# Weight 3 transferred ahead of raw chunk 5, and layer 1's second hidden product in the third output bank

## What was changed

Weight 3 is issued before raw chunk 5 and the v of chunk 4. The product of step 1 goes to bank 2, which is also the third output bank and holds the state sums of the first four chunks until the decay of chunk 4 has read them, so product 1 waits for that decay, product 2 for ramp 0 alone, and the first output for ramp 1. The second run of the code (`rep`) for inputs out of range follows the same banks.

```diff
@@ -41,6 +41,7 @@
 RAWS = 3
 EARLY_W = 3
 O_BANK, H_BANK, X_BANK, Z_BANK, H2_BANK = 0, 3, 4, 6, 4
+SPARE_BANK = O_BANK + 2
 WARM_UP = 21
 FILL = 2
 BOUND = 1e20
@@ -502,6 +503,9 @@
             e.tensor_tensor(w_hl[:, J % FT, 1, :], w_raw[:, J % RAWS, :], w_hl[:, J % FT, 0, :].bitcast(F32),
                             ALU.subtract).then_inc(s[lo_done(J)[0]], 1)
 
+        def hidden_bank(m):
+            return SPARE_BANK if m == 1 else H_BANK
+
         def pe_hidden(pe, j, slot, bank, x_lo=None):
             for i, (a, c) in enumerate(((0, 0), (1, 0), (0, 1))):
                 if c == 1 and x_lo is not None:
@@ -517,13 +521,15 @@
                 if t == 0:
                     name, count = lo_done(j)
                     pe.wait_ge(s[name], count)
-                if m >= 1:
-                    pe.wait_ge(s["ar"], m)
+                if m == 1 and s is sem:
+                    pe.wait_ge(s["u0"], decayed(FIRST))
+                elif m >= 2:
+                    pe.wait_ge(s["ar"], 1 if m == 2 else m)
                 x_lo = None
                 if j == 0:
                     pe.wait_ge(s["xhi"], x_split(s, 2 * t + 1))
                     x_lo = s["xlo"], x_split(s, 2 * t + 1)
-                pe_hidden(pe, j, t % 2, H_BANK, x_lo).then_inc(s["h"], 1)
+                pe_hidden(pe, j, t % 2, hidden_bank(m), x_lo).then_inc(s["h"], 1)
             else:
                 i = m - STEPS
                 t, j = divmod(i, FT)
@@ -537,6 +543,8 @@
 
         def pe_o(pe, s, m, tiles=range(KT)):
             t, j = divmod(m, FT)
+            if m == 0:
+                pe.wait_ge(s["ar"], 2)
             pe.wait_ge(s["gl"], m + 1)
             for k in tiles:
                 if j == 0 and 1 <= t <= TILES:
@@ -555,7 +563,7 @@
             act.wait_ge(s["h"], m + 1)
             if m >= 2:
                 act.wait_ge(s["gm"], m - 1)
-            act.activation(a_sb[:, m % 2, :], ps[:, H_BANK, :], ACT.Relu, bias=QUARTER, scale=0.25).then_inc(s["ar"], 1)
+            act.activation(a_sb[:, m % 2, :], ps[:, hidden_bank(m), :], ACT.Relu, bias=QUARTER, scale=0.25).then_inc(s["ar"], 1)
 
         def dve_gate(dve, s, m):
             dve.wait_ge(s["ar"], m + 1)
@@ -866,9 +874,9 @@
             sp_load_w(sp, sem, 1)
             sp_load_w(sp, sem, 2)
             sp.wait_ge(sem["ye"], 4)
+            sp_load_w(sp, sem, 3)
             sp_load_raw(sp, 5)
             sp_load_v(sp, 4)
-            sp_load_w(sp, sem, 3)
             sp_load_v(sp, 5)
             sp_load_w(sp, sem, 4)
             sp_load_raw(sp, 6)
```

## The computation

```python
for t in range(S):                                   # S = 768, 4 batches, 8 heads, head size 48
    state = alpha[:, :, t, :, None] * state + np.einsum('bhd,bhe->bhde', k[:, :, t], v[:, :, t])
    y[:, :, t] = np.einsum('bhd,bhde->bhe', q[:, :, t], state)
x = y.transpose(0, 2, 1, 3).reshape(B * S, H * D)     # 3072 x 384
h = x @ w_in                                         # layer 1: 384 -> 2048
g = np.where(h >= 1, h, np.where(h <= -1, 0, (h + 1) ** 2 / 4))
x = g @ w_out                                        # 2048 -> 384
h = x @ w_in2                                        # layer 2
out = (h * np.cos(h)) @ w_out2
```

## Baseline

| | us |
|---|---|
| median of 3 runs | 885.47 (884.46 to 885.57) |
| the profiled execution's own time | 884.09 |
| its span | 882.3 |
| TensorE busy | 870.9 (99%) |
| VectorE busy | 607.5 (69%) |
| ScalarE busy | 415.4 (47%) |

### One profiled run, no edit

The page is one execution under the profiler, slowest core; times in us unless marked ns, Lnnn a source line. Parts: engine busy times, 40 slices in busy tenths (PEclk is TensorE's granted clock), DMA queues, the critical chain, the costliest instruction groups (busy, mean ns, idle before and its releaser), DMA issues.

```text
span 882.3 us, 16059 instructions
## 1 busy us (share of the span) xinstructions
PE 870.9 (99%) x6528; PEld 712.3 (81%) x6528; DVE 607.5 (69%) x993; ACT 415.4 (47%) x739; POOL 0.8 (0%) x10
## 2 busy tenths in 40 slices
PE   9899999999999999999999999999999999999997
PEld 8677788888888888878888888888888888888886
DVE  8899987777777777745677865655656556565563
ACT  5555544344444434433455644544544544544543
POOL 0000000000000000000000000000000000000000
PEclk9999999999999999999999999999999999999999
DMA  6754332225123221201443301001001002000001
GB/s 189 217 171 147 120 114 77 63 65 180 42 77 113 78 77 51 109 2 36 152 170 102 150 0 72 36 1 72 36 1 72 36 0 72 36 1 0 36 1 39
DMA packets 31343, 66.53 MB, mean 75 GB/s; under 512 B 3232, under 2 KB 18080, under 8 KB 29728
## 3 DMA queue, kind: packets, MB, share of 16 engines
q1 hardware_dynamic: 30992, 65.39, 22.6%
q10 hardware_dynamic: 272, 0.05, 0.0%
HBM read 47.35 MB, written 18.09 MB: 74 GB/s over the span
## 4 chain that ended last, share of the span: by engine, by line
PE 95%; DVE 2%; DMA 1%; issue 1%; ACT 0%; SPq 0%; ACTq 0%; DVEq 0%
PE ps L547 45%; PE ps L510 43%; PE ps L351 2%; PE ps L440 2%; PE ps L392 1%; PE ps L425 1%; DMA w_raw<-w 1%; DVE dec_sb L300 1%; PE ps L247 0%; DVE dec_sb L313 0%; DMA raw_sb<-raw 0%; PE ps L403 0%; DVE kx_sb L309 0%; DVE g_hl L578 0%; DVE h_sb L562 0%
## 5 line engine op out<-in xcount | busy, mean ns | idle before, releaser
L547 PE MATMUL ps<-g_hl,w_hl 128*128 128x512 f32 x1728 | 428.6, 392 | 0.0
L510 PE MATMUL ps<-x_hl,w_hl 128*128 128x512 f32 x1728 | 423.6, 389 | 4.2 <-ACT a_sb L558 4.0
L510 PEld LDWEIGHTS ps<-x_hl,w_hl 128*128 128x128 f32 x1728 | 323.9, 188 | 73.5 <-issue 4.5
L547 PEld LDWEIGHTS ps<-g_hl,w_hl 128*128 128x128 f32 x1728 | 321.1, 188 | 70.5 <-DVE g_hl L578 0.4
L574 ACT ACTIVATE g_hl<-g_sb 128x512 fp32r<-128x512 f32 x192 | 120.5, 628 | 154.3 <-DVE g_sb L567 150.0
L578 DVE TENSOR_TENSOR g_hl<-g_sb,g_hl 128x512 fp32r<-128x512 f32 x192 | 131.9, 687 | 58.5 <-ACT g_hl L574 58.4
L591 DVE TENSOR_SCALAR a_sb<-h_sb 128x512 f32<-128x512 f32 x96 | 40.9, 426 | 140.1 <-ACT h_sb L585 140.1
L585 ACT ACTIVATE h_sb<-ps,bias 128x512 f32<-128x512 f32 x96 | 66.1, 688 | 120.6 <-PE ps L510 120.6
L599 ACT ACTIVATE h_sb<-a_sb 128x512 f32<-128x512 f32 x96 | 60.7, 632 | 66.3 <-DVE a_sb L594 66.3
L558 ACT ACTIVATE a_sb<-ps,bias 128x512 f32<-128x512 f32 x96 | 65.8, 686 | 42.9 <-PE ps L510 42.4
L562 DVE SCALAR_TENSOR_TENSOR h_sb<-a_sb 128x512 f32<-128x512 f32 x96 | 65.8, 686 | 21.5 <-ACT a_sb L558 21.5
(11 more groups left out here) (68 smaller groups left out, 303.5 us busy)
## 6 DMA issues: line engine op xcount, KB each, us to landing
w_raw<-w SPq DMA_DIRECT2D x32, 384.0 KB, 3.6
raw_sb<-raw SPq DMA_DIRECT2D x22, 448.0 KB, 4.5
x_dram<-o_hl SPq DMA_DIRECT2D x6, 1536.0 KB, 5.9
x_hl<-x_dram SPq DMA_DIRECT2D x6, 1536.0 KB, 6.4
raw_sb<-raw SPq DMA_DIRECT2D x22, 228.4 KB, 3.2
v_sb<-v_in SPq DMA_DIRECT2D x24, 192.0 KB, 3.4
out<-o_hl SPq DMA_DIRECT2D x17, 256.0 KB, 2.1
x_dram<-y_sb SPq DMA_DIRECT2D x40, 96.0 KB, 2.1
```

What stands on the lines that cost most here:

```text
L510: mm = pe.matmul(ps[:, bank, :], w_hl[:, j, a, k * P:(k + 1) * P], x_hl[:, slot, c, k, :], start=k == 0 and i == 0, stop=k == KT - 1 and i ...
L547: mm = pe.matmul(ps[:, O_BANK + k, :], w_hl[:, j, a, DM + k * P:DM + (k + 1) * P], g_hl[:, m % 3, c, :], start=j == 0 and i == 0, stop=j = ...
```

## Forecast, written ahead of the run

The prediction took TensorE as the limit (870.9 us busy), with only 4.0 us of waits for layer 1's first evacuation to win. It summed 885.47 - 1.3 = 884.2 us, 8 in 10 between 883.2 and 885.5.

## Measured

About level: a run takes 0.23% less time than it did.

| | before | after |
|---|---|---|
| median, 20 executions each | 884.81 us (883.51 to 886.33) | 882.94 us (881.98 to 883.65) |
| the profiled execution's own time | 884.09 us | 882.88 us |
| its span | 882.3 us | 881.1 us |
| TensorE busy | 870.9 us | 871.0 us |

The ratio after to before is 0.9977, with a 95% interval of 0.9971 to 0.9984: 1.9 us between the medians, where the two profiled executions differ by 1.2 us. The executions of the changed kernel also lie closer together.

The account below looks back on a forecast made before the run.

Parts of the forecast that it names:

- The long wait of TensorE ahead of product 2 (2.94 us) closes, but returns later in the layer.: Layer 1, before product 2: the 2.94 us gap closes; 1.6 of 2.9 us returns as waits at products 3 to 5.
- What counts is how far VectorE moves: 1.3 us.: VectorE, layer 1: low part of g starts at 37.8 instead of 39.13, so product 5 comes 1.3 us earlier.
- Nothing is given back behind product 5.: TensorE behind product 5: it is full there, so the 1.3 us gained earlier stays.
- Raw chunk 5, now behind weight 3, could land too late and hold up ScalarE.: ScalarE ahead of g: first half lands as late as 39.6, everything after 1.8 us back, 887.3 us; called unlikely.
- So the sum is 885.47 - 1.3.: Whole kernel: 885.47 us before, less the 1.3 us by which product 5 comes earlier, gives 884.2 us.

## Review

### Why the prediction was right in its mechanism and wrong in its size

The forecast was 884.2 us, a gain of 1.3 us, with a range from 883.2. Measured were 882.94 us, 1.9 us under the 884.81 us of before (ratio 0.9977, interval 0.9971 to 0.9984).

**The main cause.** The gain comes from the order of the transfers: with weight 3 issued ahead of raw chunk 5 and nothing else changed, the kernel took 883.08 us against 885.17 us before (ratio 0.998, interval 0.9971 to 0.9989), as much as with both parts within the intervals. It acts in two ways. Issued earlier, weight 3 has landed when ScalarE gets to it, so VectorE's queue at the start of layer 1 begins its long full stretch 1.50 us earlier, and product 5, the last TensorE instruction that waits there, starts 1.50 us earlier in the profiled executions. The same order also shortens TensorE's wait ahead of product 2, and with it goes a loss that the profiled execution of before did not have: in part of the executions, by their mean granted clocks and by the trace of a neighbouring kernel, that wait brought TensorE's clock down to half for some three microseconds.

**Step by step:**

- *The long wait of TensorE ahead of product 2 (2.94 us) closes, but returns later in the layer.* Right. In the profile after, products 1 and 2 are one run, and 0.52, 0.16 and 1.52 us of waits stand ahead of products 3 to 5. With the second bank alone (weight 3 transferred as before) 1.33, 0.16 and 1.50 us returned ahead of products 3 to 5, and product 5 stood at 56.48 us of the trace where it was 56.51. TensorE's longest wait was not the limit; it is ended by ScalarE, which takes turns with VectorE, and VectorE is full from 39.13 us to product 5.
- *What counts is how far VectorE moves: 1.3 us.* Right in kind, a little small: its low part of g 0 and product 5 both moved 1.50 us, counted from product 0 (1.39 us on the clock of the trace; product 0 began 0.11 us later). In the old order the landing sets it: in three kernels with that order (the one before, the one with the second bank alone, and the one with ten matmuls put into the wait) ScalarE's split of weight 3 stood 5.32, 4.63 and 4.58 us behind product 0 and product 5 stood 24.80, 24.13 and 24.07 us behind it, us for us. In the new order the split moved by 2.34 us and product 5 by only 1.50, because VectorE first has chunk 4's mask to finish, as the prediction had it. That VectorE's work is what comes next was tested by making two of its subtractions 1.46 us shorter in all: product 5 came 0.81 us earlier, until ScalarE was the one waited for.
- *Nothing is given back behind product 5.* Right: neither profile has a wait of TensorE's matmuls behind it, and in all eight profiles the span ends 825.8 to 826.4 us behind the start of product 5.
- *Raw chunk 5, now behind weight 3, could land too late and hold up ScalarE.* It did not: its guard ran at 35.54 us, right behind the split of weight 3, without waiting.
- *So the sum is 885.47 - 1.3.* This step failed, in its size: the loss of clock in the 2.94 us wait stood in it at nothing. It took a difference read in one execution (884.09 us, clock full throughout) from a median of three executions at the upper end (885.47; later sets gave 884.81, 885.17 and 885.23). And it priced the 2.94 us wait only by what waits behind it. In 15 of 47 executions of before the mean granted clock (1.000 is full speed throughout) was 0.997 or less, with a median of 885.65 us against 884.12 us for the nine at 1.000; in 62 executions of the five kernels whose wait ahead of product 2 is under 1 us or filled, none was. With weight 3 one transfer later than before, the profile caught the event: a wait of 3.01 us, then the clock at half from 41.4 to 44.8 us, product 2 in 3.31 us instead of 2.30 us, and product 5 1.3 us later than its transfer explains. From 884.12 us, the median at full clock, to the changed kernel's 882.94 us are 1.2 us, as between the two profiled executions and close to the 1.3 us of the forecast. The rest, 0.7 us from the median of 884.81 us and up to 1.1 us from the later ones, is put down to the clock.

**What the second bank is worth.** On top of the order, nothing that these runs can measure (883.08 against 882.94 us). Alone it was worth 1.1 us (884.05 us, ratio 0.9987, 0.9978 to 0.9996), and ten useless matmuls put into the same wait gave nearly the same (884.25 us, though with a ratio of 0.9991 whose interval of 0.9982 to 1.0 touches one). At full clock the kernel before took 884.12 us, no more than with the bank alone. So the bank seems to act by keeping TensorE's clock up, not by the earlier product; that it has no further small effect is not shown.

The Trainium skill, page TensorE: Matmul & The Clock Gate, section HAM oscillation — how this bites in real kernels, states that a wait for a transfer between bursts of matmuls can let the clock gate throttle, and that the next burst then starts slow. The traces agree in part: after an idle time of 7.53 us product 2 ran at half clock from its start (4.18 us instead of 2.30), but after 3.01 us it started at full clock, which fell about a microsecond later (3.31 us). The same page, section What's actually happening, adds that the monitor runs free of the kernel, so that its effect differs from run to run. The runs agree in effect, at least 15 of 47 executions of one kernel; what the monitor did in them no trace shows.

**What stays open.** The profiled execution of before has a full clock, so the event was seen in a neighbour of that kernel and not in a trace of its own; there it is read from the mean clocks alone. How the 1.9 us divide between the earlier queue and the clock is known only roughly: the use of weight 3 varied by 0.7 us between profiled executions with the same order of transfers, each median is uncertain by some tenths, and executions of before in which weight 3 landed late can have both a later queue and the lower clock.

### What to carry to other kernels

Where TensorE's longest wait is ended by an engine that shares a full loop with another, look up which instruction begins the full stretch and what it waited for; moving that brought more than removing the wait (here 2.1 us from one transfer used 2.3 us earlier, against 1.1 us from the second bank alone). A wait of TensorE like these of 2.94 and 3.01 us is worth closing even when it is off the chain, since it can cost the clock of what follows. And one profiled execution is not the median: list the mean granted clocks of all executions before taking a difference from one trace off a median of others.

### What the runs showed of the hardware

- The clock does not have to fall within the wait. After 3.01 us of idle time it was still full when product 2 began at 40.38 us and fell about a microsecond later, under way; with 7.53 us of idle time it fell 3.2 us after TensorE had stopped.
- The fall costs more than the slow matmuls. In the one trace that caught it at about 3 us of wait, product 2 lost 1.0 us; the states behind it came later too, and VectorE waited 1.23 us where it had been full, so product 5 lost 1.3 us.
- A transfer of 384 KB issued at the same place of the same order let ScalarE's split of it start 5.44, 4.53 and 4.63 us behind its issue in three profiled executions (31.59 to 37.03, 32.45 to 36.98, 31.53 to 36.16 us).
